# Two feed-forward layers behind a causal filter: half-array matmuls that take their columns in runs of 16, in turn from each half, and 18 matmuls behind the last product

## The edit

The four helpers of the half-array matmuls pass their output and their moving operand through `mixed`, which takes the 512 columns as 32 runs of 16, first columns 0 to 15, then 256 to 271, then 16 to 31, and so on. Both operands are walked in the same order, so the result is the same. Behind the last product, 18 matmuls on the whole array write the banks of `h_ps[0]`, which nothing reads any more: 6 of 512 columns, 6 of 256, and 6 of 512 in runs of 32.

```diff
--- before.py
+++ after.py
@@ -740,6 +740,10 @@
         def _(pe):
             HALVES = (slice(0, DB), slice(DB, P))
 
+            def mixed(v):
+
+                return v.rearrange("p (h b t) -> p b h t", h=2, t=16)
+
             def columns(g, c):
                 return slice((g * CPG + c) * P, (g * CPG + c + 1) * P)
 
@@ -750,30 +754,30 @@
 
                 w = (win_hi_a, win_lo_a, win_hi_a)[term][m]
                 x = (in_hi_a, in_hi_a, in_lo_a)[term][src]
-                return nc.tensor.matmul(bank(g, c), w[HALVES[r], columns(g, c)], x[HALVES[r], :],
+                return nc.tensor.matmul(mixed(bank(g, c)), w[HALVES[r], columns(g, c)], mixed(x[HALVES[r], :]),
                                         start=start, stop=c == 0 and r == 1 and term == 2)
 
             def in_rest(m, g, src, term, r, start=False, stop=False):
 
                 w = (win_hi_b, win_lo_b, win_hi_b)[term][m]
                 x = (in_hi_b, in_hi_b, in_lo_b)[term][src]
-                return nc.tensor.matmul(bank(g, r), w[HALVES[r], columns(g, r)], x[HALVES[r], :],
+                return nc.tensor.matmul(mixed(bank(g, r)), w[HALVES[r], columns(g, r)], mixed(x[HALVES[r], :]),
                                         start=start, stop=stop)
 
             def out_a_part(m, g, acc, c, term, r):
 
                 w = (wout_hi_a, wout_lo_a, wout_hi_a)[term][m]
                 x = (g_hi, g_hi, g_lo)[term]
-                return nc.tensor.matmul(acc_a[acc][:, :], w[HALVES[r], g * CPG + c, :],
-                                        x[HALVES[r], g % PARTS, c * TOK:(c + 1) * TOK],
+                return nc.tensor.matmul(mixed(acc_a[acc][:, :]), w[HALVES[r], g * CPG + c, :],
+                                        mixed(x[HALVES[r], g % PARTS, c * TOK:(c + 1) * TOK]),
                                         start=g == 0 and c == 0 and term == 0 and r == 1,
                                         stop=g == GROUPS - 1 and c == 1 and term == 2 and r == 0)
 
             def out_b_part(m, g, acc, c, term, r):
 
                 x = (g_hi, g_lo)[term]
-                return nc.tensor.matmul(acc_b[acc][:, :], wout_b[m][HALVES[r], g * CPG + c, :],
-                                        x[HALVES[r], g % PARTS, c * TOK:(c + 1) * TOK],
+                return nc.tensor.matmul(mixed(acc_b[acc][:, :]), wout_b[m][HALVES[r], g * CPG + c, :],
+                                        mixed(x[HALVES[r], g % PARTS, c * TOK:(c + 1) * TOK]),
                                         start=g == 0 and c == 0 and term == 0 and r == 1,
                                         stop=g == GROUPS - 1 and c == 1 and term == 0 and r == 0)
 
@@ -849,6 +853,16 @@
                                               x[:, g % PARTS, c * TOK:(c + 1) * TOK], start=False,
                                               stop=x is g_lo and c == 1)
                 mm.then_inc(parts_used, 1)
+
+                pe.wait_ge(g_ready, LAST2 + GROUPS - 1)
+                for n in (TOK, HALF):
+                    for c in range(6):
+                        nc.tensor.matmul(h_ps[0][:, c % 2 * TOK:c % 2 * TOK + n], wout_hi_a[m][:, c, :],
+                                         g_hi[:, 0, 0:n], start=True, stop=True)
+                for c in range(6):
+                    nc.tensor.matmul(h_ps[0][:, c % 2 * TOK:(c % 2 + 1) * TOK].rearrange("p (h b t) -> p b h t", h=2, t=32),
+                                     wout_hi_a[m][:, c, :], g_hi[:, 0, 0:TOK].rearrange("p (h b t) -> p b h t", h=2, t=32),
+                                     start=True, stop=True)
 
             def both_products(m, base, g, src, load, low, om, obase, og, acc, oload):
```

## The computation

```python
out = np.einsum('hk,bskhg->bshg', softmax(weight), x_unf)   # 7 taps, 8 heads of 24 features
# layer 1
h = x @ w_in                     # 192 -> 2048
g = h * np.clip(h + 3.0, 0.0, 6.0) / 6.0
x = g @ w_out                    # 2048 -> 192
# layer 2: the same shapes, with
g = np.where(h > 0.0, h, np.exp(np.minimum(h, 0.0)) - 1.0)
```

## Where the time went without the edit

| | |
|---|---|
| time before | 1119.78 us median of 3 runs (1119.65 to 1119.88) |
| span of the profiled execution | 1117.4 us (its own time is not listed apart) |
| TensorE matmul busy | 1112.0 us (100%), 9732 instructions |
| TensorE weight load busy | 1014.9 us (91%) |
| VectorE busy | 899.8 us (81%) |
| ScalarE busy | 633.1 us (57%) |
| granted TensorE clock | 1.000 |
| chain that ended last | TensorE 99% |

### Its profile

One profiled execution on the slowest core, in us unless ns is written; L12 is line 12 of the kernel. 1 busy time (PEld: TensorE's weight loads), 2 busy tenths in 40 slices (PEclk: granted clock), 3 DMA queues, 4 the chain that ended last, 5 costly groups with the idle time before them and its releaser, 6 DMA issues.

```text
span 1117.4 us, 24067 instructions
## 1 busy us (share of the span) xinstructions
PE 1112.0 (100%) x9732; PEld 1014.9 (91%) x9732; DVE 899.8 (81%) x966; ACT 633.1 (57%) x688; POOL 40.4 (4%) x39
## 2 busy tenths in 40 slices
PE   9999999999999999999999999999999999999998
PEld 8999999999999999999999999999999999999997
DVE  8897888878888787887878878788787887876776
ACT  7765655555555555555555555465555655546544
POOL 5332000000000000000000000000000000000000
PEclk9999999999999999999999999999999999999999
DMA  4310010100101001010010100001000010000000
GB/s 179 108 55 1 1 34 0 33 0 0 33 0 33 0 0 33 0 33 0 0 33 0 33 0 4 29 0 33 0 27 6 0 33 0 10 5 11 6 2 29
DMA packets 10664, 22.48 MB, mean 20 GB/s; under 512 B 1424, under 2 KB 1424, under 8 KB 10640
## 3 DMA queue, kind: packets, MB, share of 16 engines
q1 hardware_dynamic: 10496, 22.12, 6.0%
q10 hardware_dynamic: 144, 0.01, 0.0%
HBM read 15.83 MB, written 6.29 MB: 20 GB/s over the span
## 4 chain that ended last, share of the span: by engine, by line
PE 99%; DMA 0%; ACT 0%; issue 0%; DVE 0%
PE h_ps L753 31%; PE acc_a L767 31%; PE acc_b L775 21%; PE h_ps L760 16%; PE h_ps L788 0%; PE h_ps L929 0%; DMA taps<-tap_w 0%; PE acc_a L929 0%; PE acc_a L848 0%; PE acc_a L822 0%; PE acc_b L830 0%; PE acc_b L842 0%; PE acc_a L823 0%; PE acc_b L824 0%; PE acc_a L829 0%; ACT out_a L477 0%
## 5 line engine op out<-in xcount | busy, mean ns | idle before, releaser
L358 ACT CAST g_hi<-hidden 128x1024 fp32r<-128x1024 f32 x254 | 267.3, 1052 | 351.0 <-DVE hidden L589 238.0
L610 DVE TENSOR_TENSOR g_lo<-hidden,g_hi 128x1024 fp32r<-128x1024 f32 x254 | 310.8, 1224 | 126.5 <-ACT g_hi L358 126.4
L753 PE MATMUL h_ps<-in_hi_a,win_hi_a 64*128 64x512 f32 x1012 | 390.8, 386 | 0.0
L767 PE MATMUL acc_a<-g_hi,wout_hi_a 64*128 64x512 f32 x1012 | 390.8, 386 | 0.0
L767 PE MATMUL acc_a<-g_hi,wout_lo_a 64*128 64x512 f32 x1012 | 390.8, 386 | 0.0
L753 PE MATMUL h_ps<-in_hi_a,win_lo_a 64*128 64x512 f32 x1012 | 390.8, 386 | 0.0
L753 PE MATMUL h_ps<-in_lo_a,win_hi_a 64*128 64x512 f32 x1012 | 390.7, 386 | 0.0
L775 PE MATMUL acc_b<-g_hi,wout_b 64*128 64x512 f32 x1012 | 350.4, 386 | 0.0
L767 PE MATMUL acc_a<-g_lo,wout_hi_a 64*128 64x512 f32 x1012 | 310.1, 386 | 0.0
L775 PE MATMUL acc_b<-g_lo,wout_b 64*128 64x512 f32 x1012 | 310.1, 386 | 0.0
L584 DVE SCALAR_TENSOR_TENSOR hidden<-hidden,h_ps 128x1024 f32<-128x1024 f32 x126 | 153.8, 1221 | 59.9 <-ACT hidden L348 59.7
(11 more groups left out here) (119 smaller groups left out, 1216.7 us busy)
## 6 DMA issues: line engine op xcount, KB each, us to landing
xwin_a<-x_win SPq DMA_DIRECT2D x16, 259.0 KB, 2.7
raw_in<-w_in SPq DMA_DIRECT2D x8, 512.0 KB, 3.7
out_t<-out_a SPq DMA_DIRECT2D x16, 256.0 KB, 2.9
xwin_b<-x_win SPq DMA_DIRECT2D x15, 259.0 KB, 3.0
raw_out<-w_out SPq DMA_DIRECT2D x8, 384.0 KB, 3.6
out_t<-out_b SPq DMA_DIRECT2D x16, 128.0 KB, 2.3
xnext_b<-x_win SPq DMA_DIRECT2D x1, 259.0 KB, 4.2
taps<-tap_w ACTq DMA_DIRECT2D x1, 7.0 KB, 2.7
```

Source lines behind the costliest of these rows:

```text
L358: nc.scalar.copy(g_hi[:, g % PARTS, :], hidden[:, g % 2, :]).then_inc(hi_ready, 1)
L610: nc.vector.tensor_tensor(g_lo[:, g % PARTS, :], hidden[:, g % 2, :], g_hi[:, g % PARTS, :].bitcast(F32), ALU.subtract).then_inc(lo_ready, 1)
L753: return nc.tensor.matmul(bank(g, c), w[HALVES[r], columns(g, c)], x[HALVES[r], :], start=start, stop=c == 0 and r == 1 and term == 2)
L767: return nc.tensor.matmul(acc_a[acc][:, :], w[HALVES[r], g * CPG + c, :], x[HALVES[r], g % PARTS, c * TOK:(c + 1) * TOK], start=g == 0 and ...
```

## Forecast, written ahead of the run

The prediction took TensorE, through the spacing of its matmuls, to bound the kernel. It summed 1119.8 us before + 0 for the column order + 0 for the 18 matmuls = 1119.8 us, range 1117 to 1187 us.

## Timing with the edit

Slower: a run takes 5.7% more time than it did.

The changed kernel takes 1183.22 us (median of 4 runs, 1182.94 to 1184.19) against 1119.72 us before: 63.5 us more, a ratio of 1.0572 (95% interval 1.0557 to 1.0587; the ratios here are estimates over the runs and differ a little from the quotients of the medians, here 1.0567).

A forecast was written before the change was run, and what follows sets the result against it.

The forecast's parts named there:

- TensorE's spacing alone sets the time: Whole kernel: TensorE busy 1112.0 of 1117.4 us, VectorE and ScalarE far ahead, so only the spacing of matmuls counts.
- If the address generators jump freely, nothing moves: Half-array matmuls: reading and writing columns in runs of 64 bytes adds 4,816 x 0 ns; no change, chance 0.57.
- One lost column time per jump: Half-array matmuls: 32 jumps a matmul cost 13.3 ns a pair, adding 64 us, about 1184 us; slower, chance 0.30.
- The present 13 ns come from neighbouring columns in one half of a bank: Half-array matmuls: the 13 ns a pair go away, 64 us less, about 1056 us, or part of it; faster, chance 0.13.
- The 18 matmuls end in the store's shadow: Kernel's end: the new matmuls take 3.4 us within the 4.0 us of result copy and store, adding 0 us.

## Looking back

### Why the prediction was partly right: the time was named by a rival, not by the likeliest case

The forecast was 1119.8 us as the likeliest case (chance 0.57), a chance of 0.30 of slower, and a range up to 1187 us. The measured 1183.2 us is in the range, but the likeliest case did not happen. Main cause, shown: the moving operand of the half-array matmuls (the one whose columns stream through the array) is read in runs of 16 four-byte columns, and that sets a pair of them, one on each half of the rows, 13.2 ns further apart (239.6 ns in place of 226.4), which by 4,816 pairs is 63.6 us, where 63.5 us were lost.

- "TensorE's spacing alone sets the time": right. It waited 1.2 us in all after the change, and 63.6 us follow from the spacing.
- "If the address generators jump freely, nothing moves", held likeliest: this step failed. It is true of the output: with runs of 16 on the write side alone the kernel took 1119.4 us beside 1119.2 before. It is false of the read side: with runs of 16 there alone it took 1183.3 us. The forecast treated both operands as one question. Nothing in the rows supported a price of 0 for the read. They had one hint against it: a pair took 226.4 ns where 512 columns at 2.4 GHz take 213.3, so something beside the columns' time was already being paid; the forecast saw this and left it without a cause. Whether those 13 ns and the price of the runs have one cause isn't shown. The Trainium skill (Advanced Engine Details and Errata, PSUM Cachelines) says that any non-contiguous pattern in PSUM slows matmuls significantly; the measurements disagree, since with the output in runs of 2 a matmul took 226.6 ns, as contiguous. Runs of a single column weren't tried.
- "One lost column time per jump, 64 us, about 1184 us", the strongest way to the other side: the time is right to 1 us, the mechanism is not. By it runs of 32 would have given 1151 us and runs of 8 1248 us; they gave 1167.1 and 1200.0 us. Runs of 64, with 7 jumps each, gave 1119.3 us where it would have 1133: no loss at all. It also counted 32 jumps where a matmul of 32 runs has 31, which is worth 2 us. The right number was luck, at one run length.
- "The present 13 ns come from neighbouring columns in one half of a bank", 64 us less: nothing of it. No pattern of 512 four-byte columns took less than contiguous ones. Most of the 13 ns goes with the 4-byte operands: a matmul of 512 columns of a 2-byte type, contiguous, took 215.9 ns, one of 4-byte columns 226.6. Whether weights or moving operand make this difference wasn't separated.
- "The 18 matmuls end in the store's shadow": right. With them alone added, the kernel took 1119.45 us beside 1119.22, a ratio of 1.0001, and the last ended 0.5 us before the span's end. They take 3.6 us, not the 3.4 of the sum, in which those in runs of 32 had the price of contiguous ones.

Ruled out as causes: the granted clock (1.00 in both); other engines' traffic (half-array pairs in runs of 16, put behind the last product where the other engines are idle, took 240.0 ns as well); the size of the weight load (240 ns with 128, 64 or 32 weight columns); and the three-level pattern as such (two halves in turn in runs of 64: 1119.3 us). What stays open is the rule by which the reader loses time. It depends on run length, step and the number of columns together. With 512 columns, runs of 8 took 233 ns every 16 or 32 columns, 243 ns from two halves in turn and 280 ns every 64 columns; runs of 16 took 233 ns every 24 columns and 240 every 32, which at 256 columns cost 0.9 ns over contiguous. The Trainium skill (SBUF — State Buffer, the note on cachelines under Door 1) has reads at full bandwidth when at least two accesses hit each 16-byte line; runs of 16 have four, as contiguous columns have, and lost 13 ns, so that rule doesn't cover it. No run here isolates what in the step makes the difference.

### What to carry to other kernels

Where TensorE bounds a kernel with 4-byte operands, keep the moving operand contiguous, or in runs of 64 columns or more; but measure the step too, for runs of 64 every 72 columns took 232.5 ns and a contiguous read that starts 4 columns into the row 231.6, against 226.9. Reorder, if one must, in the output of the matmul: runs of 16 there cost the full kernel nothing, and runs of 2 cost nothing in blocks of 32 matmuls. A few such blocks behind the last product, each on its own line, price patterns in one execution; times of the full kernel worked out from them were off by 0 to 7 us, as a change of block alone moves a spacing by 1 to 2 ns. And when one size confirms a cost model, try a second and a third before believing it.

### What the runs showed of the hardware that was not expected

- The read side and the write side of a matmul differ widely: runs of 2 columns took 339.7 ns on the read side and 226.6 ns on the write side (512 columns, 4 bytes).
- For 4-byte columns the spacing was 226.6 ns at 512, 174.1 at 384, 146.3 at 320 and 119.7 at 256, so 13 to 14 ns over the columns' time; at 448 it was 202.5 to 206.6 and at 480 216.9, 16 to 20 ns over; at 192 and 128 columns it was 110.9 and 110.3, so it did not fall further.
- The 2-byte type took 215.9 ns for 512 columns. The Trainium skill (TensorE: Matmul & The Clock Gate, Back-to-back issue gap) gives the gap of an isolated matmul at the full clock as the columns' time and 2.5 ns. The 2-byte type here, though in a stream, agrees with that (2.6 ns over), and 4 bytes do not (13.3). It also gives about 131 ns a matmul for a sustained stream of 512 columns, which no run here shows.
- Where a contiguous read starts matters a little: 4 columns into the row 231.6 ns and 16 columns 228.7, against 226.9 from its start (all as the spacing of 32 matmuls).
